# A routed-expert kernel on one core: the first rows of the final layer gathered inside the last expert tile

### What is the reference?

```python
def reference(...):
    attn_out = _attn_ref(q, k, v, centroids)          # 2 x 8 heads, 768 tokens, masked by cluster
    x = attn_out.transpose(0, 2, 1, 3).reshape(B * S, H * D)
    x = _moe_ref(x, ...)                              # top 2 of 8 experts
    return _moe2_ref(x, ...)

def _moe_ref(x, w_gate, w_noise, noise, w1, w2):
    ...                                               # top2, top2_w: softmax over the two best
    for e in range(E):
        for k in range(2):
            mask = top2[:, k] == e
            h = np.maximum(x[mask] @ w1[e], 0.0)
            out[mask] += top2_w[mask, k, None] * (h @ w2[e])

def _moe2_ref(x, w1, w2, w3, w_out):
    h = np.maximum(np.maximum(x @ w1, x @ w2), x @ w3)
    return h @ w_out                                  # 512 -> 768 -> 512
```

### Which lines change?

For the first group of 256 tokens the rows in the last tile's slot are treated apart. VectorE works out, ahead of the second to last tile, which tokens have a row in the last slot, a one-hot matrix of those, indices with that slot left out, and gates set to zero where they don't apply. GpSimd gathers group 0 within the last tile, once the store of the tile before has landed, and only then stores the last tile. TensorE turns the one-hot matrix and multiplies the last tile's output, still on chip, by it; VectorE adds that product from PSUM. The splits of the final weights stand behind the h parts of the last tile: weights 0 and 1 before the last tile's output is copied, the third behind it, and the low parts of the third and fourth behind the sum's own. There are three raw buffers, so that three final weights load without a wait.

```diff
-        f_raw = sb("f_raw", [P, 2, GC * DM])
+        f_raw = sb("f_raw", [P, 3, GC * DM])
 # SyncE
-                if i >= 2:
-                    sp.wait_ge(s_fh, 2 * (i - 1))
-                    sp.wait_ge(s_fl, 2 * (i - 1))
+                if i >= 3:
+                    sp.wait_ge(s_fh, 2 * (i - 2))
+                    sp.wait_ge(s_fl, 2 * (i - 2))
 # GpSimd
+            def gather_results(g, source, index, column):
+                for t in range(2):
+                    for n, y in ((0, y1), (1, y2)):
+                        at = column(t, n)
+                        pool.indirect_dma_start(
+                            out=y[:, t, :], out_offset=None, in_=source,
+                            in_offset=bass.IndirectOffsetOnAxis(ap=index[:, at:at + 1], axis=0)
+                            ).then_inc(s_gat[t], 16)
...
+                if k == TILES - 1:
+                    pool.wait_ge(s_safe, 1)
+                    gather_results(0, moe_dram[0:ROWS - P, :], safe_at, lambda t, n: 2 * n + t)
                 pool.wait_ge(s_ya, k + 1 + 1)
                 pool.wait_ge(s_yd, k + 1 + 1)
                 first, count = slot_rows(k)
                 pool.dma_start(moe_pd[:, first:first + count, :], y_sb[:, 0:count, :]).then_inc(s_yst, 16)
             pool.wait_ge(s_yst, 16 * TILES)
-            for g in range(GROUPS):
-                if g >= 1:
-                    pool.wait_ge(s_comb, 2 * g)
-                    pool.wait_ge(s_fxp, 2 * g)
...
+            for g in range(1, GROUPS):
+                pool.wait_ge(s_comb, 2 * g)
+                pool.wait_ge(s_fxp, 2 * g)
+                gather_results(g, moe_dram, slots, lambda t, n: TT * n + 2 * g + t)
 # TensorE, small tile
+                if not after:
+                    pe.wait_ge(s_lhot, 2)
+                    for t in range(2):
+                        mm = pe.transpose(xp_bank(0)[:, t * P:(t + 1) * P], last_hot[:, t, :], ident)
+                    mm.then_inc(s_lsp, 1)
                 second_layer(k, 1, lambda c: h + c // 2 + 1 + 2)
 # TensorE, behind the last tile
+            pe.wait_ge(s_lsel, 1)
+            pe.wait_ge(s_ya, TILES + 1)
+            for t in range(2):
+                pe.matmul(rows_bank(t), last_sel[:, t, :], y_sb[:, 0, :], start=True, stop=True).then_inc(s_lyp, 1)
 # ScalarE, small tile
-                if last:
-                    act.wait_ge(s_split_d, 8 * TILES + 8)
                 for half in range(2):
-                    if last:
-                        ffn_high(0, half)
                     act.wait_ge(s_rowp, 2 * i + half + 1)
...
                 if last:
-                    for i in (1, 2):
+                    act.wait_ge(s_lsp, 1)
+                    act.copy(last_sel[:], xp_bank(0)[:, 0:RT].rearrange("p (t r) -> p t r", t=2)).then_inc(s_lsel, 1)
+                    act.wait_ge(s_split_d, 8 * TILES + 8)
+                    for i in (0, 1):
                         ffn_high(i, 0)
                         ffn_high(i, 1)
...
-            ffn_high(3, 0)
-            ffn_high(3, 1)
+            ffn_high(2, 0)
+            ffn_high(2, 1)
...
             combined_high(0)
+            ffn_high(3, 0)
+            ffn_high(3, 1)
 # VectorE, small tile
-                for c in range(2):
-                    if last:
-                        ffn_low(0, c)
-                    else:
-                        split_low(k + 1, c)
+                if not last:
+                    split_low(k + 1, 0)
+                    split_low(k + 1, 1)
...
                 if last:
-                    ffn_low(1, 0)
-                    ffn_low(1, 1)
-                    dve.wait_ge(s_wused, 4 * k + 2)
-                    ffn_low(2, 0)
-                    ffn_low(2, 1)
+                    for i in (0, 1):
+                        ffn_low(i, 0)
+                        ffn_low(i, 1)
 # VectorE, ahead of the second to last tile
+            own = slots[:].rearrange("p (n t) -> p n t", n=2)[:, :, 0:2]
+            last_from = float((RUNS - 1) * P)
+            step(dve.tensor_copy(first_slot[:], own))
+            step(dve.tensor_scalar(in_last[:], first_slot[:], last_from, None, ALU.is_ge))
+            step(dve.tensor_scalar(not_last[:], first_slot[:], last_from, None, ALU.is_lt))
+            step(dve.tensor_tensor(safe_slot[:], first_slot[:], not_last[:], ALU.mult))
+            dve.tensor_copy(safe_at[:].rearrange("p (n t) -> p n t", n=2), safe_slot[:]).then_inc(s_safe, 1)
+            step(dve.tensor_tensor(last_row[:], first_slot[:, 0], first_slot[:, 1], ALU.max))
+            step(dve.tensor_scalar(last_row[:], last_row[:], -last_from, None, ALU.add))
+            for t in range(2):
+                dve.tensor_scalar(last_hot[:, t, :], row_no, last_row[:, t:t + 1], None,
+                                  ALU.is_equal).then_inc(s_lhot, 1)
+            for n, gate in enumerate((gate1, gate2)):
+                step(dve.tensor_tensor(first_gate[:, n], gate[:, 0:2], not_last[:, n], ALU.mult))
+                step(dve.tensor_tensor(last_gates[:, n], gate[:, 0:2], in_last[:, n], ALU.mult))
+            step(dve.tensor_tensor(last_gate[:], last_gates[:, 0], last_gates[:, 1], ALU.add))
             unit(UNITS - 1, 1)
             small(3 * UNITS, 10 * UNITS, 0)
 # VectorE, behind the last tile
+            def combine_first():
+                for t in range(2):
+                    dve.wait_ge(s_gat[t], 32)
+                    dve.tensor_scalar(y1[:, t, :], y1[:, t, :], first_gate[:, 0, t:t + 1], None,
+                                      ALU.mult).then_inc(s_comb1, 1)
+                    dve.wait_ge(s_comb1, t + 1)
+                    step(dve.scalar_tensor_tensor(y1[:, t, :], y2[:, t, :], first_gate[:, 1, t:t + 1],
+                                                  y1[:, t, :], ALU.mult, ALU.add))
+                for t in range(2):
+                    dve.wait_ge(s_lyp, t + 1)
+                    dve.scalar_tensor_tensor(y1[:, t, :], rows_bank(t), last_gate[:, t:t + 1], y1[:, t, :],
+                                             ALU.mult, ALU.add).then_inc(s_comb, 1)
...
-            combine(0)
+            combine_first()
             combined_low(0)
-            ffn_low(3, 0)
-            ffn_low(3, 1)
+            for i in (2, 3):
+                ffn_low(i, 0)
+                ffn_low(i, 1)
```

More of the change, by code:

```diff
@@ L119, in cluster_attention_moe_ffn @@
         slots = sb("slots", [P, 2 * TT], U32)
+        first_slot = sb("first_slot", [P, 2, 2])
+        in_last = sb("in_last", [P, 2, 2])
+        not_last = sb("not_last", [P, 2, 2])
+        safe_slot = sb("safe_slot", [P, 2, 2])
+        safe_at = sb("safe_at", [P, 4], U32)
+        first_gate = sb("first_gate", [P, 2, 2])
+        last_gates = sb("last_gates", [P, 2, 2])
+        last_gate = sb("last_gate", [P, 2])
+        last_row = sb("last_row", [P, 2])
+        last_hot = sb("last_hot", [P, 2, P])
+        last_sel = sb("last_sel", [P, 2, P])
         row_token = sb("row_token", [P, RUNS], U32)
@@ L299, in cluster_attention_moe_ffn @@
         s_ffree = sem("out_buffer_free")
-        s_fraw = [sem(f"ffn_raw_loaded{c}") for c in range(2)]
+        s_fraw = [sem(f"ffn_raw_loaded{c}") for c in range(3)]
         s_fh = sem("ffn_high_parts_ready")
         s_fl = sem("ffn_low_parts_ready")
+        s_safe = sem("indices_outside_last_slot_ready")
+        s_lhot = sem("last_slot_rows_marked")
+        s_lsp = sem("last_slot_marks_in_psum")
+        s_lsel = sem("last_slot_marks_turned")
+        s_lyp = sem("last_slot_rows_in_psum")
         s_gat = [sem(f"rows_gathered{t}") for t in range(2)]
@@ L530, in _ @@
             for i, w in enumerate((ffn_w1, ffn_w2, ffn_w3, ffn_out)):
-                if i >= 2:
-                    sp.wait_ge(s_fh, 2 * (i - 1))
-                    sp.wait_ge(s_fl, 2 * (i - 1))
-                sp.dma_start(f_raw[:, i % 2, :].rearrange("p (c n) -> p c n", n=w.shape[1]),
-                             w.rearrange("(c p) n -> p c n", p=P)).then_inc(s_fraw[i % 2], 16)
+                if i >= 3:
+                    sp.wait_ge(s_fh, 2 * (i - 2))
+                    sp.wait_ge(s_fl, 2 * (i - 2))
+                sp.dma_start(f_raw[:, i % 3, :].rearrange("p (c n) -> p c n", n=w.shape[1]),
+                             w.rearrange("(c p) n -> p c n", p=P)).then_inc(s_fraw[i % 3], 16)
             sp.sem_inc(s_ffree, 1)
@@ L1074, in ffn_high @@
                 at = slice(half * KC * G // 2, (half + 1) * KC * G // 2)
-                act.wait_ge(s_fraw[i % 2], 16 * (i // 2 + 1))
-                act.copy(f_hi[i][:, at], f_raw[:, i % 2, at]).then_inc(s_fh, 1)
+                act.wait_ge(s_fraw[i % 3], 16 * (i // 3 + 1))
+                act.copy(f_hi[i][:, at], f_raw[:, i % 3, at]).then_inc(s_fh, 1)
             def second_layer(k, last):
@@ L1446, in ffn_low @@
                 dve.wait_ge(s_fh, 2 * i + half + 1)
-                dve.tensor_tensor(f_lo[i][:, at], f_raw[:, i % 2, at], f_hi[i][:, at].bitcast(F32),
```

(1 more changed line is left out.)

### Where does the old version spend its time?

One profiled execution on the slowest core, in us unless ns is written; L12 is line 12 of the kernel. 1 busy time (PEld: TensorE's weight loads), 2 busy tenths in 40 slices (PEclk: granted clock), 3 DMA queues, 4 the chain that ended last, 5 costly groups with the idle time before them and its releaser, 6 DMA issues.

```text
span 964.7 us, 17264 instructions
## 1 busy us (share of the span) xinstructions
PE 889.1 (92%) x5777; PEld 755.2 (78%) x5777; DVE 582.4 (60%) x913; ACT 484.5 (50%) x841; POOL 147.7 (15%) x162
## 2 busy tenths in 40 slices
PE   5999999999999249999999999999993999999998
PEld 4667767766776148998989989899872999999997
DVE  4777777687776657857667676676764323323322
ACT  4776676777666226656556475664753111111111
POOL 2321222221121011111010110201002011011000
PEclk9999999999999659999999999999996999999999
DMA  5112112112100177967768677787844121011000
GB/s 113 26 42 51 41 41 49 41 24 65 41 0 17 54 253 262 346 221 266 262 235 290 233 272 252 237 284 231 280 169 169 34 65 43 22 66 43 22 22 22
DMA packets 119661, 125.62 MB, mean 130 GB/s; under 512 B 45520, under 2 KB 90704, under 8 KB 119632
## 3 DMA queue, kind: packets, MB, share of 16 engines
q1 hardware_dynamic: 112944, 102.69, 33.3%
q0 software_dynamic: 6688, 22.55, 6.9%
HBM read 110.80 MB, written 14.42 MB: 130 GB/s over the span
## 4 chain that ended last, share of the span: by engine, by line
PE 76%; DVE 11%; issue 6%; ACT 4%; DMA 2%; POOL 1%; DVEq 0%; SPq 0%; ACTq 0%; POOLq 0%
PE ps L811 18%; PE ps L813 18%; PE ps L812 17%; PE ps L728 6%; PE ps L758 4%; PE ps L718 3%; PE ps L683 3%; PE ps L694 2%; PE ps L720 2%; DVE negmax L1280 2%; DVE w_lo L1428 1%; PE ps L680 1%; DVE q_hl L1223 1%; PE ps L804 1%; ACT k_top L978 1%
## 5 line engine op out<-in xcount | busy, mean ns | idle before, releaser
L1428 DVE TENSOR_TENSOR w_lo<-raw,w_hi 128x1024 fp32r<-128x1024 f32 x152 | 182.2, 1223 | 73.2 <-ACT w_hi L1059 72.8
L1059 ACT CAST w_hi<-raw 128x1024 fp32r<-128x1024 f32 x152 | 155.5, 1051 | 49.8 <-PE ps L813 49.8
L811 PE MATMUL ps<-xT_hi,ffn_w_hi 128*128 128x256 f32 x432 | 124.0, 287 | 3.5 <-DVE xT_lo L1528 1.8
L812 PE MATMUL ps<-xT_lo,ffn_w_hi 128*128 128x256 f32 x432 | 123.4, 286 | 0.0
L813 PE MATMUL ps<-xT_hi,ffn_w_lo 128*128 128x256 f32 x432 | 123.4, 286 | 0.0
L811 PE MATMUL ps<-xT_hi,w_hi 128*128 128x256 f32 x384 | 109.8, 286 | 1.9 <-DVE xT_lo L1436 1.9
L1280 DVE TENSOR_REDUCE negmax<-ps 128x1 f32<-128x768 f32 x96 | 91.6, 954 | 31.3 <-PE ps L720 30.7
L812 PE MATMUL ps<-xT_lo,w_hi 128*128 128x256 f32 x384 | 109.7, 286 | 0.0
L813 PE MATMUL ps<-xT_hi,w_lo 128*128 128x256 f32 x384 | 109.7, 286 | 0.0
L811 PE MATMUL ps<-w_hi,hT_hi 128*128 128x512 f32 x248 | 98.8, 398 | 2.8 <-DVE hT_lo L1486 2.8
L813 PE MATMUL ps<-w_hi,hT_lo 128*128 128x512 f32 x248 | 97.4, 393 | 0.0
(11 more groups left out here) (176 smaller groups left out, 1636.6 us busy)
## 6 DMA issues: line engine op xcount, KB each, us to landing
raw<-in_moe_w SPq DMA_DIRECT2D x152, 512.0 KB, 4.4
expert_out<-y_sb POOLq DMA_DIRECT2D x12, 512.0 KB, 3.5
f_raw<-in_ffn_w SPq DMA_DIRECT2D x3, 1536.0 KB, 10.4
qk<-in_q SPq DMA_DIRECT2D x16, 192.0 KB, 2.6
qk<-in_k SPq DMA_DIRECT2D x16, 192.0 KB, 3.1
vals<-in_v SPq DMA_DIRECT2D x16, 192.0 KB, 3.3
x<-x_pair SPq DMA_DIRECT2D x8, 384.0 KB, 3.1
out<-y_sb SPq DMA_DIRECT2D x6, 512.0 KB, 2.8
```

The costliest lines, as they stand in the source:

```text
L811: pe.matmul(dst, a_hi, b_hi, start=first, stop=False)
L812: pe.matmul(dst, a_hi, b_lo, start=False, stop=False)
L1059: act.copy(w_part(0, c), raw[:, c, :]).then_inc(s_split_a, 1)
L1428: dve.tensor_tensor(w_part(1, c), raw[:, c, :], w_part(0, c).bitcast(F32), ALU.subtract).then_inc(s_split_d, 1)
```

### What were the times without the change?

| what | value |
|---|---|
| median time | 967.1 us |
| profiled execution's own time | 966.59 us |
| its span | 964.7 us |
| PE busy | 889.1 us (92%) |
| DVE busy | 582.4 us (60%) |
| ACT busy | 484.5 us (50%) |
| PE busy, from 730 to 745 us | 1.97 us |
| granted TensorE clock, 740 to 745 us | 0.50 of full speed |

### Faster or slower?

Faster: a run takes 0.97% less time than it did.

The kernel with the change takes 958.4 us (957.13 to 959.51), the kernel before 967.62 us in the same comparison; the ratio is 0.9903, with a 95% interval of 0.9888 to 0.9917, so the change takes off 9.4 us (8.0 to 10.8).

A forecast was written before the change was run, and what follows sets the result against it. The prediction took VectorE's queue to end last, bounding the final layer's start. From 967.1 us it took off 9.4 us for the earlier first matmul and added 0.5 us for the small operations: 958.2 us, range 955.5 to 961.2.

The forecast's parts named there:

- first step: Between last tile and final layer: single steps until 745.66 us; store (2.64 us) and gathers (last 3.66 us) leave this path.
- VectorE's queue ends last: Ahead of the final layer: VectorE's low halves run to about 728.2 us, then the sum ends at 732.4 us.
- the low parts of the last tile's h rows: On VectorE in the last tile: they come about 1.3 us earlier, ending near 720.1 instead of 721.2 us.
- From the sum's end to the first matmul: At the final layer's start: 3.8 us as before, so the first matmul moves to about 736.2 us.
- The low clock: At the final layer's start: left as it is, with no gain or loss counted.
- The small operations: Fourteen VectorE operations ahead of the second to last tile: 0.5 us allowed for TensorE waiting on them.
- main step: Store and gathers run under the last tile, so the final layer's first matmul comes 9.4 us earlier.
- the other side: Small operations and third and fourth weights' low parts hold TensorE over 9 us: about 969 us; chance of slower 0.02.
- The third weight's low parts: On VectorE within the final layer's first group: they end near 739.5 us, about when TensorE wants them.

### Why was the prediction right?

**The main cause: the last tile's store and the gathers left the chain, and the splits left their place ahead of the last copy and of the sum.** The prediction's first step was that the time between the last tile and the final layer is a row of single steps, in which a store of 2.64 us and four gathers are on the path and can be hidden under the last tile. That was right: from the first turn of the last tile's h rows to the final layer's first matmul it took 28.39 us before and 20.08 us after, and the chain of waits after has neither store nor gather in it. It takes both parts. With the early gather alone, the splits in their old order and two raw buffers, the kernel took 963.09 us instead of the 967.62 before: the third weight's load took 8.2 us instead of 6.4, and that weight's low parts still stood ahead of the sum. With the new order and the third buffer alone it took 969.13 us: y was copied 4.2 us earlier, but its store met the load of the fourth weight and took 6.36 us instead of 2.64.

**VectorE's queue ends last.** The prediction added up VectorE's work to the end of the sum and came to 15.1 us behind the first turn; it was 14.5 us (734.32 - 719.80). The parts held as well: the low parts of the last tile's h rows ended 2.85 us behind the first turn, as forecast. That this engine is the bound, and not the gathered rows or TensorE's product, was shown by moving the two low parts of the second final weight behind the sum: it then ended 12.1 us behind the first turn instead of 14.5. (Both of these runs had VectorE's signal to TensorE, of which the next point speaks, moved ahead.)

**From the sum's end to the first matmul: this step failed.** The prediction took the 3.8 us of before. It was 5.56 us (739.88 - 734.32). The change moves the fourth weight's high parts behind the sum's own on ScalarE, VectorE waits for them ahead of its low parts, and behind this wait, in program order, stands VectorE's signal that the first PSUM banks are free, for which TensorE waits. With the signal moved ahead of these low parts the step was 3.8 us again, and the start 1.75 us earlier. With a copy of 1.05 us put ahead of those high parts on ScalarE, the start came 1.0 us later. In the trace before, the high parts had been ready long before, so the same line held nothing up.

**The low clock was not left as it is.** The prediction carried over the stretch at half clock at the final layer's start. Before, TensorE ran at the lower of its two levels (1.2 GHz) until about 751.6 us, 5.9 us behind the first matmul; after, until about 743.0 us, 3.2 us behind it. At the low clock these matmuls come every 0.21 us, at the full one every 0.12 us, so 2.7 us less of it is worth 2.7 x (1 - 0.12 / 0.21) = 1.2 us, about the 1.22 us by which the final layer got shorter. The windows view shows the stretch, first of the kernel before, then of the kernel after (columns: window, its length, busy time and count of PE, PEld, DVE, ACT and POOL, granted clock, share and GB/s of the DMA engines):

```profile
745.00:750.00 5.00, 4.34 (x20) 4.37 (x21) 3.54 (x3) 0.00 (x0) 4.08 (x4) 0.50 0.35 105
750.00:755.00 5.00, 5.00 (x37) 5.00 (x36) 0.84 (x2) 0.37 (x1) 0.61 (x1) 0.82 0.35 108
```
```profile
735.00:740.00 5.00, 1.47 (x8) 1.10 (x6) 3.69 (x4) 3.91 (x4) 2.56 (x2) 0.50 0.17 52
740.00:745.00 5.00, 5.00 (x31) 5.00 (x32) 4.36 (x3) 0.00 (x0) 2.90 (x3) 0.69 0.51 141
745.00:750.00 5.00, 5.00 (x44) 5.00 (x43) 0.84 (x2) 0.37 (x1) 0.00 (x0) 1.00 0.06 22
```

Why the low clock lasted only 3.2 us in the change isn't shown. In the four other runs of this study whose first matmuls followed one another without a wait it lasted 4.8 to 5.9 us, 5.9 us with the copy put ahead on ScalarE, which started the layer only 1.0 us later than the change does.

**The small operations** were allowed 0.5 us and cost 0.74 us, at the fourth to last tile; the prediction had put them at the second to last.

So the main step was right, but that the total came so near (958.2 us forecast, 958.4 measured) was luck: 1.75 us for the signal that was not seen stand against 0.6 us on VectorE and 1.2 us of low clock that were not counted on. The price that the prediction gave the other side, about 969 us if TensorE were held for over 9 us, doesn't follow from its numbers: 9 us on top of its 958.2 make 967.2. The third weight's low parts held nothing up in the change: they ended at 741.0 us, with TensorE still on the first two weights. They would have, and did, in the run that moved the second weight's low parts there too.

### What carries over to other kernels?

When work is moved in an engine's program, look at the signals that stand behind it: a release that cost nothing before can inherit the waits of what was moved ahead of it. A step brought forward is worth only what the next one makes of it; a store issued 4 us earlier, but into a large load, landed no earlier to speak of. And where the first matmuls of a stage run at the low clock, starting them earlier may give back part of the gain, here 0.9 us of 1.75.

### What did the runs show of the hardware?

The signal is passed by VectorE's sequencer, not in line with VectorE's arithmetic: in the change its record stands at 739.8 us, 0.1 us behind the high part that it was held by, although the low parts ahead of it in the program run until 744.4 us. The Trainium skill's page "Perfetto Trace Analysis", section "Sequencer Loop", says that engine instructions are pushed into a queue while control instructions run in the sequencer itself; the trace agrees. It is a trap in reading: the chain of waits puts the 2.1 us that TensorE waited for the signal down to the third weight's two low parts on VectorE, of which the second hadn't ended yet, and the releaser was ScalarE's cast, which the chain doesn't name there.

Starting TensorE's stream 1.75 us earlier did not bring the rise of the clock forward: counted from the first turn of the last tile's h rows, it came at about 23.2 us in the change and at 23.6 us with VectorE's signal moved ahead. So with the signal ahead the matmuls ran at the low clock for 5.3 us (736.47 to about 741.8) instead of 3.2, which at 0.12 and 0.21 us a matmul is the 0.9 us by which the rest of the kernel got longer. What decides when the clock rises was not tried.
